# Two GpSimd orders and the last output tile of a fused attention and MLP kernel

**Profile.** One profiled execution on the slowest core, in us unless ns is written; L12 is line 12 of the kernel. 1 busy time (PEld: TensorE's weight loads), 2 busy tenths in 40 slices (PEclk: granted clock), 3 DMA queues, 4 the chain that ended last, 5 costly groups with the idle time before them and its releaser, 6 DMA issues.

```text
span 567.3 us, 9217 instructions
## 1 busy us (share of the span) xinstructions
PE 560.4 (99%) x3408; PEld 498.6 (88%) x3408; DVE 360.9 (64%) x628; ACT 252.9 (45%) x510; POOL 256.9 (45%) x283
## 2 busy tenths in 40 slices
PE   9999999999999999999999899999999999999997
PEld 6889888889989899898888798988989899998996
DVE  5975878766743895467988954679863634344333
ACT  2665334655544444435455344354454434434420
POOL 3663435457534572213777732137563333233311
PEclk9999999999999999999999999999999999999999
DMA  8970203321222222012022120120222222221142
GB/s 325 408 279 3 111 0 109 106 85 50 70 75 74 61 72 69 25 57 74 20 69 76 61 63 30 56 75 20 75 75 75 75 67 65 75 74 58 36 150 111
DMA packets 23870, 49.07 MB, mean 87 GB/s; under 512 B 2186, under 2 KB 3346, under 8 KB 23826
## 3 DMA queue, kind: packets, MB, share of 16 engines
q1 hardware_dynamic: 23232, 46.65, 24.2%
q0 software_dynamic: 448, 1.71, 1.0%
q10 hardware_dynamic: 146, 0.13, 0.1%
HBM read 45.34 MB, written 3.15 MB: 85 GB/s over the span
## 4 chain that ended last, share of the span: by engine, by line
PE 87%; DVE 8%; POOL 2%; issue 2%; ACT 1%; DVEq 0%; POOLq 0%; ACTq 0%
PE banks L1179 14%; PE banks L1180 14%; PE banks L1178 14%; PE banks L1455 11%; PE banks L1457 11%; PE banks L1458 11%; PE banks L1248 2%; PE banks L1202 2%; PE banks L1236 2%; PE banks L1292 2%; DVE al L775 1%; PE banks L1224 1%; PE banks L1312 1%; POOL tl L373 1%; DVE u L948 1%
## 5 line engine op out<-in xcount | busy, mean ns | idle before, releaser
L373 POOL TENSOR_TENSOR w2l<-raw,w2h 128x512 fp32r<-128x512 f32 x56 | 74.4, 1330 | 154.4 <-ACT w2h L508 154.4
L1455 PE MATMUL banks<-th,al 128*128 128x384 f32 x392 | 132.0, 337 | 2.2 <-DVE h1l L851 1.5
L1457 PE MATMUL banks<-tl,ah 128*128 128x384 f32 x392 | 132.3, 337 | 0.0
L1458 PE MATMUL banks<-th,ah 128*128 128x384 f32 x392 | 132.0, 337 | 0.0
L508 ACT ACTIVATE snap<-banks 128x384 f32<-128x384 f32 x84 | 41.1, 490 | 126.3 <-PE banks L1458 126.3
L775 DVE TENSOR_TENSOR al<-raw,ah 128x512 fp32r<-128x512 f32 (+1 forms) x112 | 88.9, 815 | 5.4 <-ACT ah L508 4.4
L1066 DVE TENSOR_TENSOR snap<-banks,snap 128x384 f32<-128x384 f32 x84 | 46.4, 552 | 64.9 <-PE banks L1458 64.8
L1455 PEld LDWEIGHTS banks<-th,al 128*128 128x128 f32 x392 | 73.6, 188 | 10.8 <-issue 3.4
L1457 PEld LDWEIGHTS banks<-tl,ah 128*128 128x128 f32 x392 | 73.5, 188 | 6.1
L1458 PEld LDWEIGHTS banks<-th,ah 128*128 128x128 f32 x392 | 73.6, 188 | 0.0
L373 POOL TENSOR_TENSOR raw<-raw 128x256 f32<-128x256 f32 x84 | 68.3, 828 | 2.2
(11 more groups left out here) (178 smaller groups left out, 910.1 us busy)
## 6 DMA issues: line engine op xcount, KB each, us to landing
raw<-w1b_dram SPq DMA_DIRECT2D x16, 512.0 KB, 3.3
raw<-w2b_dram SPq DMA_DIRECT2D x32, 256.0 KB, 2.7
raw<-w1a_dram SPq DMA_DIRECT2D x12, 512.0 KB, 3.4
raw<-w2a_dram SPq DMA_DIRECT2D x24, 256.0 KB, 3.4
kTs<-kT_dram SPq DMA_DIRECT2D x8, 384.0 KB, 8.8
qTs<-qT_dram SPq DMA_DIRECT2D x8, 384.0 KB, 9.3
vns<-vn_dram SPq DMA_DIRECT2D x8, 384.0 KB, 8.7
kns<-kn_dram SPq DMA_DIRECT2D x8, 384.0 KB, 9.9
```

The source lines that it names most:

```text
L373: return nc.gpsimd.tensor_tensor(o, i0, i1, ALU.subtract)
L1455: mm(o[:, 0:HALF], al[:, a, cols], th[b][:, t, k, :], start=start and k == 0, stop=False, skip_group_check=True)
L1457: mm(o[:, 0:HALF], ah[:, a, cols], tl[b][:, t, k, :], start=False, stop=False, skip_group_check=True)
L1458: last = mm(o[:, 0:HALF], ah[:, a, cols], th[b][:, t, k, :], start=False, stop=(k == 1), skip_group_check=True)
```

**Timings so far.**

| what | value |
|---|---|
| time, median of 3 runs | 569.21 us (569.1 to 570.84) |
| time of the profiled execution | 569.11 us |
| span of the profiled execution | 567.3 us |
| granted TensorE clock, mean of the span | 1.0 |
| TensorE matmul (PE) busy | 560.4 us, 99% |
| TensorE weight load (PEld) busy | 498.6 us, 88% |
| VectorE (DVE) busy | 360.9 us, 64% |
| ScalarE (ACT) busy | 252.9 us, 45% |
| GpSimd (POOL) busy | 256.9 us, 45% |
| chain of waits that ended last | PE 87%, DVE 8%, POOL 2%, issue 2%, ACT 1% |

**Task.**

```python
def _moe_ref(x, w_tok1, w_tok2, w_ch1, w_ch2):
    xt = x.transpose(0, 2, 1)
    h = np.maximum(xt @ w_tok1, 0.0) @ w_tok2
    u = x + h.transpose(0, 2, 1)
    h2 = np.maximum(u @ w_ch1, 0.0) @ w_ch2
    return (u + h2).astype(np.float32)

def _moe2_ref(x, w_ch1, w_ch2):          # batch 2, seq 768, d_model 512, hidden 2048
    X = np.fft.fft(np.fft.fft(x, axis=1), axis=2)
    u = x + np.real(X).astype(np.float32)
    mu = np.mean(u, axis=-1, keepdims=True)
    var = np.mean((u - mu) ** 2, axis=-1, keepdims=True)
    un = (u - mu) / np.sqrt(var + 1e-06)
    ch = np.maximum(un @ w_ch1, 0.0) @ w_ch2
    return (u + ch).astype(np.float32)

def reference(**kwargs):
    attn_out = _attn_ref(**attn_kwargs)   # 2 x 8 heads x 768 x 64
    x = attn_out.transpose(0, 2, 1, 3).reshape(B, S, H * D)
    return _moe2_ref(_moe_ref(x, **moe_kwargs), **moe2_kwargs)
```

**Modification.** It has three parts. In step 0 of the first stage GpSimd makes the low parts of the block sums in the order T2, T1, T3, T4 (before: T2, T3, T1, T4), which is the order in which ScalarE makes the high parts; TensorE's product with T3 waits for a count of 4 in place of 2. In step 1 of stages 1 and 2 GpSimd's `fold_sum` waits until VectorE has made the low parts of h1. In the last step the h0 part of the last down tile is finished as a group of its own, its second half is added to `u` early, and its h1 part is made in halves of 256 columns: the first into the tile's own bank on top of the h0 part, the second into bank 7 from zero. Each half then has its own count and its own addition.

```diff
--- before.py
+++ after.py
@@ -224,7 +224,7 @@
         p_read = sem("dft2_p_read")
         p_done, q_done, q_ready, y_added = sem("dft2_p_done"), sem("dft2_q_done"), sem("q_copied"), sem("dft_added")
         ve_ready, rstd_ready, un_ready = sem("var_ready"), sem("rstd_ready"), sem("un_ready")
-        s_out = sem("out_stored")
+        kept_added, s_out = sem("last_tile_kept_half_added"), sem("out_stored")
 
         consts = [(c1, c1h, c1l, NA, NK1), (s1, s1h, s1l, NA, HALF), (c2, c2h, c2l, 2, NK2), (s2, s2h, s2l, 2, NK2)]
 
@@ -457,10 +457,10 @@
             down_lo(0, 1)
             combos12(1)
             combos34(1)
-            for k, ready in ((T2, 1), (T3, 4), (T1, 4), (T4, 6)):
+            for k, ready, step in ((T2, 1, 1), (T1, 2, 1), (T3, 4, 2), (T4, 6, 2)):
                 pool.wait_ge(sum_hi, ready)
                 source = tb[0][:, B22, :, :] if k == T2 else ts[0][:, k - T2, :, :]
-                minus(tl[0][:, k, :, :], source, f(th[0][:, k, :, :])).then_inc(sum_lo, 1 if k in (T2, T3) else 2)
+                minus(tl[0][:, k, :, :], source, f(th[0][:, k, :, :])).then_inc(sum_lo, step)
             nc.gpsimd.memset(e1raw[:, :], 0.0).then_inc(erow_zero, 1)
             for p in range(NP):
                 ch, j = place(p)
@@ -492,6 +492,7 @@
                 if fourier and j == 0:
                     fold_dif(ch - 1, 0)
                 if fourier and j == 1:
+                    pool.wait_ge(hl_ready, 4 * p + 3)
                     fold_sum(ch - 1, 2)
                     row_sum(ch - 1)
                     row_lo(ch - 1)
@@ -1160,13 +1161,16 @@
                 if not ahead:
                     side_lo(ch, j, 4)
                     side_lo(ch, j, 5)
+            n, kept = 2 * NC - 1, slice(FH, DM)
+            dve.wait_ge(down_done, 12 * (NP - 1) + NC)
+            nc.vector.tensor_tensor(u[:, n, kept], bank[NC - 1][:, kept], u[:, n, kept], ALU.add).then_inc(kept_added, 1)
             for t in range(NC - 1):
                 add_out(3, t)
-            n = 2 * NC - 1
-            for half in range(2):
+            dve.wait_ge(kept_added, 1)
+            for half, source in enumerate((bank[NC - 1], bank[7])):
                 cols = slice(half * FH, (half + 1) * FH)
-                dve.wait_ge(down_done, 12 * NP)
-                nc.vector.tensor_tensor(u[:, n, cols], bank[NC - 1][:, cols], u[:, n, cols], ALU.add).then_inc(o_added, 1)
+                dve.wait_ge(down_done, 12 * NP + half)
+                nc.vector.tensor_tensor(u[:, n, cols], source[:, 0:FH], u[:, n, cols], ALU.add).then_inc(o_added, 1)
 
 
         @block.tensor
@@ -1531,7 +1535,7 @@
                 pe.wait_ge(snap_ready, 3 * p + 2)
                 pe.wait_ge(blo_ready, p + 1)
                 if p == 0:
-                    pe.wait_ge(sum_lo, 2)
+                    pe.wait_ge(sum_lo, 4)
                 product(p, S3, T3, bank[6], False)
                 pe.wait_ge(x_ready, 3 * p + 1)
                 behind = ch in (1, 2) and j == 2
@@ -1571,8 +1575,22 @@
                 else:
                     side(p, 5)
                     down(p - 1, 11)
-            for n in range(12):
-                down(NP - 1, n)
+            cols, kept = slice((NC - 1) * L, NC * L), slice(FH, DM)
+            for n in range(11):
+                if n != NC - 1:
+                    down(NP - 1, n)
+                    continue
+                pe.wait_ge(hl_ready, 4 * NP)
+                mm3(bank[n][:, :], h0h[:, cols], h0l[:, cols], w2h[:, 0, :], w2l[:, 0, :], False,
+                    True).then_inc(down_done, 1)
+            pe.wait_ge(kept_added, 1)
+            pe.wait_ge(x_ready, 3 * NP)
+            hi, lo = h1h[:, (NP - 1) % 2, cols], h1l[:, (NP - 1) % 2, cols]
+            for o, outs in ((bank[NC - 1], slice(0, FH)), (bank[7], kept)):
+                for k, (stay, move) in enumerate(((lo, w2h), (hi, w2l), (hi, w2h))):
+                    last = mm(o[:, 0:FH], stay, move[:, 1, outs], start=(outs is kept and k == 0), stop=(k == 2),
+                              skip_group_check=True)
+                last.then_inc(down_done, 1)
 
 # ---- launch ----
 def _folded():
```

**Outcome.** Change in run time: -0.25%.

The changed kernel took 567.53 us (median of 20 runs, 566.85 to 569.35) against 569.04 us of the kernel before (20 runs, 568.41 to 570.84). The ratio is 0.9975, with a 95% interval of 0.9965 to 0.9985: faster by 1.4 us, 0.9 to 2.0 us by the interval; the medians are 1.5 us apart. The profiled execution took 567.56 us, its span is 565.7 us (before 567.3), the granted clock 1.0.

A forecast was written before the change was run, and what follows sets the result against it. The prediction took TensorE as the bound nearly everywhere, so other engines' changes pay only where it idles behind them. Its terms, 0.65 + 1.4 + 0 = 2.05 us off 569.2, gave 567.15 us; it predicted 567.1 us, range 566.3 to 568.5.

The forecast's parts named there:

- the first term: Step 0 of the first stage: T4's low part comes sooner, TensorE loses 0.44 us idle and about 0.2 us behind: 0.65 us.
- the second: Step 1 of stage 2: with the fold sum behind them, h1's low parts come about 1.5 us sooner, less 0.1: 1.4 us.
- The 0.2 us: Product behind T4's in step 0: about 0.2 us gained, since VectorE's low parts, 2.66 us beside GpSimd's run, get free sooner.
- The step that failed: Stage 2: fold sum and edge row (1.47 us and more), moved behind, press on VectorE and ScalarE, giving back 0.1 us.
- Stage 1 unchanged: Stage 1: it shows no such wait for h1's low parts and should stay as it was.
- The last tile: End of the kernel: VectorE is busy with five additions until 564.18, so an earlier first half gives 0.
- The slower case: Postponed fold sum holds up ScalarE's edge row and followers, 1.47 us in each of two stages, T3's product waiting: about 571.5 us.

**Why the prediction was right on the whole, and which two terms were off.**

The forecast was 567.1 us, between 566.3 and 568.5; 567.53 us were measured, 1.5 us less than before where 2.05 were summed up. The main cause of the gain is GpSimd's new order in the first stage: T4's low part and, behind it, VectorE's low parts of the next weights come sooner, which brought 0.95 us by trace. The wait of the fold sum in stage 2 brought 0.5 us net, and the last tile next to nothing. In stage 2 VectorE's low parts of h1, for which TensorE had stood idle 1.48 us, no longer stand behind GpSimd's fold sum, which brought 1.62 us; the main cause of the shortfall is that the postponed fold sum made VectorE wait in its turn, which took 1.1 us back.

The two errors have opposite signs: the first term was 0.3 us too small and the second 0.9 us too large. That the sum is off by little more than half a microsecond is in part luck. The chances fared less well: the change measured is 0.25%, which lies in "within 0.3%" with its 0.34 and not in "faster" with 0.62, though the interval, 0.15 to 0.35%, doesn't part the two.

**The order of the low parts: right in kind, too small.** The forecast was that T1's low part fills GpSimd's 1.14 us of idle time, that TensorE loses its 0.44 us wait at the product with T4 and 0.2 us behind it: 0.65 us. That part alone brought 0.97 us by trace (568.09 us, ratio 0.9982). The term that was mis-sized is the 0.44 us. An idle time in the rows starts at the modelled end of the last matmul, 0.34 us after its start, while matmuls follow each other at 0.17 us; so the listed 0.44 us stood for a lag of 0.61 us, and the restart cost 0.07 us more. The 0.2 us were nearly right: VectorE's two low parts of the next weights went from 2.66 to 1.01 us, and the delay at S4 that this removed was 0.26 us. With one more GpSimd subtraction behind T4's low part, T4's product came as early as in the changed kernel, but VectorE's two low parts took 2.29 us and TensorE lost 1.2 us, so their length hangs on what GpSimd does beside them.

**The wait of the fold sum: the mechanism right, the give-back wrong by a factor of ten.** The forecast was 1.5 us less 0.1 us. TensorE did come 1.62 us ahead: the two fold low parts took 1.85 us in place of 2.94, and the first of h1's low parts, which had run beside GpSimd's edge row, 0.55 in place of 1.08. (The forecast had the fold low parts end before the sum does at 318.90; they ended at 319.18.) But 1.1 us came back within 9 us. The step that failed was that the fold sum and edge row, moved behind, would merely press on VectorE and ScalarE. In truth VectorE had nothing to do without the sum: it idled 0.92 us, then made its fold half slower (0.74 us in place of 0.43) beside GpSimd's edge row, so the next low parts and the next hidden sum came late, and TensorE waited 0.39 us for the one and 0.22 us for a low part of the transform behind it, which with lag and restart are 0.70 and 0.41 us. The prediction had priced the sum's 1.47 us on GpSimd but not followed who waits for its end. The wait alone, without the two other parts, gave back 1.10 us; delayed by one more VectorE step it gave back 1.79 us; with the sum moved to VectorE 0.63 us; and released one VectorE instruction earlier, 0.05 us, and that kernel took 566.44 us.

Why the earlier release costs nothing is a matter of what VectorE reads. Beside a GpSimd subtraction or sum, VectorE's instructions with two SBUF operands stood until GpSimd's ended (0.41 us became 1.26, 1.01 became 2.29 to 2.66), while those with one operand in PSUM kept their 0.54 to 0.55 us, also where they began in the midst of GpSimd's run (0.55 us at 87.51 us, with GpSimd's run from 84.72 to 90.19); beside a GpSimd memset, which reads nothing, the pair kept its 1.01 us. So h1's second low part, read from PSUM, bears the fold sum beside it, and the low part of the weights that the sum does hold up is one that TensorE doesn't wait for. The Trainium skill, page "SBUF — State Buffer", section "Who interferes with whom", says that a VectorE instruction with two SBUF inputs contends with a GpSimd instruction that reads SBUF, and not with one that only writes; the traces here agree, with 1.26 us for 0.41 beside the fold sum and 1.01 us unchanged beside the memset.

**Stage 1 unchanged: right.** TensorE's lead over the kernel before was 1.06 us ahead of it, 1.00 us in its step 2 and 1.06 us behind it. Two lines of the kernel before:

```profile
205.49 1.48 POOL L437 TENSOR_TENSOR misc<-u 128x512 f32<-128x512 f32 x1
...
207.55 0.43 DVE L965 TENSOR_TENSOR eo<-misc 128x256 f32<-128x256 f32 x1 [1.28 <-POOL misc L437]
```

GpSimd's fold sum started at 205.49 us, after h1's low parts had ended at 204.83, so the new wait never bound. The second line shows what the forecast for stage 2 lacked: VectorE stood idle 1.28 us for this sum already in the kernel before. It cost nothing there because TensorE began step 2 at 207.39, only 0.16 us ahead of VectorE's fold half; in stage 2 of the changed kernel the fold half comes 1.58 us behind the start of step 2.

**The last tile: right.** No gain was forecast because the two half additions follow on the fifth whole one without idle. The part alone gave 0.08 us from the first whole addition to the last half. With the fifth addition cut to one column, the two banks gave 0.25 us, so the two banks do gain and VectorE's fifth addition hid it (one execution of each kernel).

**The slower case didn't occur.** It needed T3's product to wait for its later low part and the postponed sum to hold up ScalarE. TensorE had no wait at T3's product, and what was given back came by way of VectorE.

**What to carry to other kernels.**

When a helper engine's instruction is moved behind a critical one, ask who waits for its end as carefully as what it no longer blocks: here the move freed 1.6 us and cost 1.1. Place it beside a critical instruction that it can't hold up (here one whose operand is in PSUM), so that it neither blocks nor comes late. And read an idle time of TensorE as the gap between two starts less the usual pace: 0.44 us in the list was 0.68 us in the run here.

**What the hardware showed that was not expected.**

In four of the fourteen profiled executions some 1.8 us were lost within the first 11 us. The kernel with the last tile alone shows it; the rows are TensorE's first matmuls, of the kernel before and then of that one:

```profile
6.36 1.61 PE L1202 MATMUL banks<-qTs,kTs 64*128 64x128 f32 x24
7.89 0.71 PE L1216 MATMUL banks<-state 128*128 128x128 f32 x4
```

```profile
6.65 2.93 PE L1205 MATMUL banks<-qTs,kTs 64*128 64x128 f32 x24
9.52 1.21 PE L1219 MATMUL banks<-state 128*128 128x128 f32 x4
```

The same 24 score matmuls take 2.93 us in place of 1.61 and the four behind them 1.21 in place of 0.71, 1.8 and 1.7 times as long, while from 12.7 us on the next 24 take 1.61 us again. That is near half the pace, as between the two levels of 1.2 and 2.4 GHz, though the granted clock is listed as 1.00 over 6.0 to 9.5 us in both. What TensorE had done before was the same, six warm-up matmuls over 3.57 us from 1.26 us on. The page "TensorE: Matmul & The Clock Gate" of the Trainium skill, Part 1, warns that the clock events of a trace can be unreliable; if it was the clock, the listed one didn't show it, and no run here shows that it was. What decides between the two starts stays open. It matters here because 1.8 us is more than the whole change, and a median of few runs falls on one side or the other.
